# Two feed-forward layers: ScalarE rounds the weights' high halves, GpSimd subtracts for the low halves

**Profile.** How to read it: one execution, slowest core, us unless ns; L and a number is a source line. 1 busy time by engine, 2 the same in 40 slices (tenths; PEclk the granted TensorE clock), 3 DMA queues, 4 the chain that set the end, 5 groups by cost and what they waited for, 6 DMA issues and landing times.

```text
span 659.6 us, 8805 instructions
## 1 busy us (share of the span) xinstructions
PE 620.9 (94%) x3000; PEld 488.3 (74%) x3000; DVE 509.3 (77%) x949; ACT 289.6 (44%) x617; POOL 299.7 (45%) x384
## 2 busy tenths in 40 slices
PE   5798889999997999999999949999999999999995
PEld 2555667777785888888888838888888888888884
DVE  3858886888888777788888677777777777777775
ACT  1766874333334333343333452444454444544442
POOL 3946675999222222256999934222222222222221
PEclk9987999999998999999999988999999999999999
DMA  8868561332000000012233110000010000100001
GB/s 246 226 166 212 157 180 40 97 95 65 0 1 0 1 1 0 1 32 79 82 97 95 57 39 1 0 2 0 1 65 0 1 0 2 65 0 1 0 1 64
DMA packets 42380, 35.83 MB, mean 54 GB/s; under 512 B 14880, under 2 KB 31264, under 8 KB 42336
## 3 DMA queue, kind: packets, MB, share of 16 engines
q1 hardware_dynamic: 42336, 35.27, 18.6%
HBM read 30.93 MB, written 3.15 MB: 52 GB/s over the span
## 4 chain that ended last, share of the span: by engine, by line
PE 28%; DVE 27%; issue 23%; ACT 9%; POOL 6%; DMA 3%; SPq 2%; POOLq 0%; ACTq 0%; DVEq 0%
PE ps L504 12%; POOL g_lo L383 6%; DVE tmp_b L737 6%; DVE tmp_a L733 5%; PE ps L463 4%; PE ps L465 4%; PE ps L464 4%; DVE tmp_b L735 4%; ACT tmp_b L606 4%; DVE g_raw L721 4%; DVE tmp_b L739 3%; ACT tmp_b L604 3%; DMA q_t<-q_t_dram 2%; PE ps L419 2%; PE ps L428 1%
## 5 line engine op out<-in xcount | busy, mean ns | idle before, releaser
L383 POOL TENSOR_TENSOR g_lo<-g_raw,g_hi 128x512 fp32r<-128x512 f32 x95 | 126.5, 1331 | 303.5 <-ACT g_hi L581 286.9
L463 PE MATMUL ps<-x_hi,win_hi 128*128 128x512 f32 x384 | 151.1, 393 | 0.0
L464 PE MATMUL ps<-x_lo,win_hi 128*128 128x512 f32 x384 | 150.5, 392 | 0.0
L465 PE MATMUL ps<-x_hi,win_lo 128*128 128x512 f32 x384 | 150.4, 392 | 0.0
L620 ACT ACTIVATE tmp_a<-tmp_b,bias_two 128x512 f32<-128x512 f32 x48 | 34.8, 725 | 145.8 <-DVE tmp_b L766 145.8
L751 DVE TENSOR_SCALAR tmp_b<-tmp_b 128x512 f32<-128x512 f32 x48 | 51.5, 1073 | 58.9 <-ACT tmp_b L616 58.9
L604 ACT ACTIVATE tmp_b<-tmp_b 128x512 f32<-128x512 f32 x48 | 30.4, 633 | 127.8 <-DVE tmp_b L739 127.8
L504 PE MATMUL ps<-wout_hi,g_hi 128*128 128x512 f32 x188 | 75.4, 401 | 10.9 <-DVE x_lo L713 8.4
L463 PEld LDWEIGHTS ps<-x_hi,win_hi 128*128 128x128 f32 x384 | 72.2, 188 | 16.3
L465 PEld LDWEIGHTS ps<-x_hi,win_lo 128*128 128x128 f32 x384 | 72.1, 188 | 16.3
L464 PEld LDWEIGHTS ps<-x_lo,win_hi 128*128 128x128 f32 x384 | 72.1, 188 | 16.0
(11 more groups left out here) (71 smaller groups left out, 1046.1 us busy)
## 6 DMA issues: line engine op xcount, KB each, us to landing
stage_in<-w_in_dram SPq DMA_DIRECT2D x32, 256.0 KB, 2.6
stage_out<-w_out_dram SPq DMA_DIRECT2D x32, 256.0 KB, 2.6
v_win<-v_dram SPq DMA_DIRECT2D x24, 192.0 KB
k_t<-k_t_dram SPq DMA_DIRECT2D x8, 384.0 KB, 4.6
q_t<-q_t_dram SPq DMA_DIRECT2D x24, 128.0 KB, 3.6
v_rows<-v_dram SPq DMA_DIRECT2D x12, 256.0 KB, 5.4
out_dram<-stage_out SPq DMA_DIRECT2D x6, 256.0 KB, 2.0
out_dram<-stage_in SPq DMA_DIRECT2D x6, 256.0 KB, 2.4
```

The lines of the kernel that those rows point to most:

```text
L383: nc.gpsimd.tensor_tensor(g_lo[m % 3][:], g_raw[m % 2][:], g_hi[m % 3][:].bitcast(F32), ALU.subtract).then_inc(g_lo_done, 1)
L463: nc.tensor.matmul(dst, win_hi[c][:, k, :], x_hi[t][:, k, :], start=(k == 0), stop=False)
L464: nc.tensor.matmul(dst, win_hi[c][:, k, :], x_lo[t][:, k, :], start=False, stop=False)
L465: last = nc.tensor.matmul(dst, win_lo[c][:, k, :], x_hi[t][:, k, :], start=False, stop=(k == KD - 1))
```

**Timings so far.**

| what | value |
|---|---|
| time, median of 3 runs | 660.91 us (660.22 to 661.99) |
| the profiled execution: its time, its span | 661.28 us, 659.6 us |
| busy: TensorE, VectorE, ScalarE, GpSimd | 94%, 77%, 44%, 45% |
| 110 to 120 us: TensorE, VectorE, ScalarE, GpSimd | 9.74, 8.93, 3.10, 8.73 us of 10 |
| 170 to 180 us: the same | 10.00, 8.08, 3.96, 2.23 us of 10 |
| starts of L733 in the chain of waits, later stretch | 312.27 and 318.13 us |
| L733 alone, when nothing else runs beside it | 0.42 to 0.44 us |

**Computes.**

```python
def _moe_ref(x, w_in, w_out) -> np.ndarray:
    h = x @ w_in
    g = h * np.cos(h)
    return (g @ w_out).astype(np.float32)
...
def _moe2_ref(x, w_in, w_out) -> np.ndarray:
    h = x @ w_in
    sp = np.where(h > 20.0, h, np.log1p(np.exp(np.minimum(h, 20.0))))
    g = h * np.tanh(sp)
    return (g @ w_out).astype(np.float32)
...
    attn_out = _attn_ref(**attn_kwargs)
    B, H, S, D = attn_out.shape
    x = np.ascontiguousarray(attn_out.transpose(0, 2, 1, 3)).reshape(B * S, H * D)
    x = _moe_ref(x=x, **moe_kwargs)
    return _moe2_ref(x=x, **moe2_kwargs)
```

**Change tried.** ScalarE makes the high halves of all weight tiles that are split during the first feed-forward layer (the last ten pairs of the first layer's; all of `w_in` and twelve of sixteen tiles of `w_out` of the second's). It does so once a step, after g_hi and before the absolute value. GpSimd waits for them and subtracts. During attention, and for the last four tiles of `w_out`, GpSimd makes both halves as before.

```diff
+    ACT_FROM = NU // 8
+    ACT_OUT_TO = 2 * C - LAG - 1
...
             def split_in(n):
-                if n >= C:
-                    pool.wait_ge(h_mm, STEPS - 2 * C + n + 1)
-                split(n, stage_in, win_in, win_hi, win_lo, win_hi_done, win_split)
+                if n < ACT_FROM:
+                    high_half(n, n + 1, stage_in, win_in, win_hi, win_hi_done)
+                else:
+                    pool.wait_ge(act_win_hi_done, n - ACT_FROM + 1)
+                nc.gpsimd.tensor_tensor(win_lo[n % C][:], stage_in[n % 2][:], win_hi[n % C][:].bitcast(F32),
+                                        ALU.subtract).then_inc(win_split, 1)
...
+            def win_hi_part(n):
+                act.wait_ge(win_in[n % 2], 16 * (n // 2 + 1))
+                if n >= C:
+                    act.wait_ge(h_mm, STEPS - 2 * C + n + 1)
+                nc.scalar.copy(win_hi[n % C][:], stage_in[n % 2][:]).then_inc(act_win_hi_done, 1)
+
+            def wout_hi_part(n):
+                act.wait_ge(wout_in[n % 2], 16 * (n // 2 + 1))
+                if n >= C:
+                    act.wait_ge(y_mm, 4 * (STEPS - 2 * C + n + 1))
+                nc.scalar.copy(wout_hi[n % C][:], stage_out[n % 2][:]).then_inc(act_wout_hi_done, 1)
...
                     copy_finished(n)
+                    if n < C - ACT_FROM:
+                        win_hi_part(ACT_FROM + n)
+                        wout_hi_part(ACT_FROM + n)
+                    if n >= STEPS - C:
+                        win_hi_part(C + n - (STEPS - C))
+                    if n >= STEPS - C + LAG + 1:
+                        wout_hi_part(C + n - (STEPS - C + LAG + 1))
 
                     act.wait_ge(r_ready, n + 1)
```

More of the change, by code:

```diff
@@ L184, in attention_ffn @@
         wout_hi_done = sem("wout_hi_done")
+        act_win_hi_done = sem("act_win_hi_done")
+        act_wout_hi_done = sem("act_wout_hi_done")
         win_split = sem("win_split")
@@ L348, in _, with high_half @@
             nc.gpsimd.memset(bias_halfpi[:], math.pi / 2).then_inc(bias_set, 1)
-            def split(n, stage, staged, hi, lo, hi_done, done):
+            def high_half(n, count, stage, staged, hi, hi_done):
                 pool.wait_ge(staged[n % 2], 16 * (n // 2 + 1))
                 nc.gpsimd.tensor_scalar(hi[n % C][:], stage[n % 2][:], 1.0, 0.0, ALU.mult, ALU.add).then_inc(hi_done, 1)
-                pool.wait_ge(hi_done, n + 1)
-                nc.gpsimd.tensor_tensor(lo[n % C][:], stage[n % 2][:], hi[n % C][:].bitcast(F32),
-                                        ALU.subtract).then_inc(done, 1)
+                pool.wait_ge(hi_done, count)
             def split_in(n):
-                if n >= C:
-                    pool.wait_ge(h_mm, STEPS - 2 * C + n + 1)
-                split(n, stage_in, win_in, win_hi, win_lo, win_hi_done, win_split)
-            def split_out(n):
-                if n >= C:
+                if n < ACT_FROM:
[4 more added lines that the diff above has]
+                                        ALU.subtract).then_inc(win_split, 1)
+            def split_out(n):
+                if n < ACT_FROM:
+                    high_half(n, n + 1, stage_out, wout_in, wout_hi, wout_hi_done)
+                elif n < ACT_OUT_TO:
+                    pool.wait_ge(act_wout_hi_done, n - ACT_FROM + 1)
+                else:
                     pool.wait_ge(y_mm, 4 * (STEPS - 2 * C + n + 1))
-                split(n, stage_out, wout_in, wout_hi, wout_lo, wout_hi_done, wout_split)
+                    high_half(n, n - ACT_OUT_TO + ACT_FROM + 1, stage_out, wout_in, wout_hi, wout_hi_done)
+                nc.gpsimd.tensor_tensor(wout_lo[n % C][:], stage_out[n % 2][:], wout_hi[n % C][:].bitcast(F32),
+                                        ALU.subtract).then_inc(wout_split, 1)
             for u in range(1, NP):
```

**Forecast.** The VectorE and ScalarE loop, not TensorE, was taken to bound the split steps; 3 us early, 4 late and 2 to 3 in single-split steps, less some slack, were taken as 8 us, giving 668.5 us, range 657 to 673.

**After the run.** Run time went up by 1.4%.

| what | before | after |
|---|---|---|
| median time | 661.45 us (660.22 to 663.56) | 671.76 us (669.59 to 673.34) |
| ratio | | 1.0138, 95% interval 1.0105 to 1.0172 |
| span of the profiled execution | 659.6 us | 669.9 us |
| first to last cosine product of the first layer (starts) | 109.60 to 376.14 us | 110.07 to 384.77 us |

The change makes the kernel slower, by 1.4%. Now and then an execution of any kernel is slower than its others by over 1.5%, and the ratios leave those out. A ratio can differ by up to 0.3% from the quotient of the medians.

The account below looks back on a forecast made before the run.

Parts of the forecast that it names:

- the loop of VectorE and ScalarE: While weights are split in the first feed-forward layer: it bounds the kernel, 5.87 us a step against 5.16 without weights.
- GpSimd and VectorE wait for each other's instruction in progress: In the split steps: mutual blocking makes the loop long; win_hi held to 1.06 us, L733 taking 1.27 us.
- The sum for a step: Loop in the split steps: 5.87 - 0.83 + 0.53 + 0.67 = 6.2 us, 0.33 us longer.
- The first term: Range reduction's L733 in the loop: GpSimd idles when it comes, which gives back 0.83 us a step.
- The multiply-and-add ahead of the clamp: L737 in the loop: g_lo starts earlier against it, so it goes from 0.95 to 1.49 us, 0.53 us more.
- the clamp 0.67: L739 in the loop: win_lo comes right behind g_lo, so about 1.4 us instead of 0.73, 0.67 us more.
- the ten early steps: First feed-forward layer from 104 us: the longer loop adds 3 us in all.
- the twelve late ones: Late split steps of the first feed-forward layer: the longer loop adds 4 us in all.
- the single splits: Steps 32 to 35, only w_in split: up to 0.7 us more a step, 2 to 3 us together.
- slack between TensorE and VectorE: Across the first feed-forward layer: it absorbs some of the added time, leaving 8 us.
- The other side: L739 gets in ahead of win_lo, loop falls to TensorE's 5.2 us, kernel near 650 us; faster by over 0.3%: 0.17.

**Why the prediction was right.**

The forecast was 668.5 us within 657 to 673, slower; measured were 671.76 us against 661.45. The main cause: with the rounding of the high halves gone from GpSimd, the subtraction for w_in's low half follows directly on the one for g, and VectorE's clamp, which lies on the loop that sets the pace, waits for it (1.41 us instead of 0.73). A step of that loop went from 5.87 to 6.15 us in the first layer's ten early and twelve late steps, and from 5.48 to about 6.15 us in the steps where only w_in is split. With the same change and GpSimd told to make the low halves only after the clamp, the loop fell to 5.19 us and the kernel to 647.05 us.

Point by point:

- That the loop of VectorE and ScalarE bounds the kernel there, not TensorE: right. With the loop at 6.15 us TensorE waited 4.5 us between 105 and 165 us for the low half of g, where it had waited 0.2 us; with the loop cut to 5.19 us that wait was gone.
- That GpSimd and VectorE wait for each other's instruction in progress: right. With w_in's low half cut into two instructions the clamp fell from 1.41 to 0.85 us and the kernel from 671.8 to 656.3 us, although GpSimd took longer for the pieces.
- The sum for a step was 5.87 - 0.83 + 0.53 + 0.67 = 6.24 us, written as 6.2; measured were 6.15. The first term is the mis-sized one. It is what the range reduction's second instruction gives back when GpSimd no longer holds it, and was taken as 1.27 less 0.44 us. The 1.27 is the chain's figure, without what overlaps the product, and the 0.44 includes that. Like for like it fell from 1.27 to 0.35 us, which is 0.92. The multiply-and-add ahead of the clamp lost 0.54 us (0.95 to 1.49) and the clamp 0.67 (0.73 to 1.40), as forecast.
- Over the layer the forecast had 3 us for the ten early steps, 4 for the twelve late ones and 2 to 3 for the single splits, 9 to 10 in all. The trace has 2.6, 3.2 and 2.4 us, 8.2 in all. With the change in the early stretch alone the first layer grew by 2.6 us, with the late stretch alone by 5.6 us.
- The step that failed: slack between TensorE and VectorE was to absorb some of the loss, 1 to 2 us. It absorbed next to none. TensorE did have work in hand: behind the early stretch it kept to its own 5.5 us a step without a pause while VectorE caught up at 5.18. But VectorE was the one on the path all the way: between 105 and 200 us it waited for nothing but ScalarE's cosine, before and after. At the change of token blocks TensorE stood for 4.07 us (4.16 after) until VectorE had written x_lo, the low half of the finished block, and it resumed 3.04 us late (0.5 us of that from before the first product), and these 3.0 us still stood at step 31. At the end of the layer it waited for x_lo again, 8.4 us before and 10.1 after, and resumed 8.6 us late.
- So the forecast of 8 us for a layer that lost 8.2 is in part luck: a sum that was 1 to 2 us too high, less an absorption that did not take place.
- The rest of the 10.3 us between the two profiled executions lies elsewhere: 0.5 us ahead of the first layer, and 1.5 us in the last twelve matmuls of a kind, 3.06 us before and 4.61 us after in the chains of waits. The second does not follow the change: the same twelve took 4.52 us with the change in the early stretch alone and 3.02 us with it in the late stretch alone. No run ties the first to the change either.
- ScalarE's added copies cost the loop nothing to speak of: with two idle copies a step added to the kernel before, a step took 5.88 us against 5.87, though that kernel's median was 0.4% higher. Its trace has 1.2 us of that in one step at a lower clock, and a kernel with nothing added on ScalarE, only GpSimd's order changed, had much the same there (6.84 us against 6.99); the rest stays open.
- The other side, the loop falling to 5.2 us, called TensorE's pace, and the kernel to 650 us: that end exists, but only with GpSimd told to wait for the clamp (5.19 us, 647.05 us). And 5.2 us is not TensorE's pace. It is the loop's own when GpSimd is out of its way. TensorE's is 5.5 us a step: from step 20 to 30 VectorE runs at 5.53 us and waits 1.2 us a step for it, and in the free steps of the early stretch, where VectorE took 5.18 us, TensorE still took 5.49 to 5.59. This touched the alternative and the slack, not the sum for a step.

**What to carry to other kernels.**

When two engines block each other by whole instructions, taking work off the one that looks idle shifts when its remaining long instructions meet the busy one's, and that can cost more than the work saved. Line up the two timelines over one step of the loop and ask, for each instruction on the path, which one of the other engine will be in progress when it is issued. Then place the other engine's long instructions, with a wait or in smaller pieces, where the path runs on a third engine: here one wait turned a change of +1.4% into -2.2%. And before counting on slack, look at what the next synchronisation point waits for: work that one engine has done ahead is worth nothing if it must stop there for the slower one.

**What the runs showed of the hardware.**

- A VectorE instruction on SBUF data issued while GpSimd works on SBUF data ended 0.3 us (clamp, 0.43 us alone) or 0.56 us (two SBUF inputs) after the GpSimd instruction in progress; its recorded duration includes the wait. Instructions that read one input from PSUM kept 0.69 us throughout, also beside GpSimd's subtraction for g.
- When both engines had instructions queued they took turns: GpSimd's next instruction came in between two VectorE instructions that stood 0.02 us apart. That is why the clamp waits for the subtraction of w_in's low half, though VectorE had just been served.
- Cutting a GpSimd instruction of 1.75 us into two of 2.08 us together let VectorE in between, and took 0.54 us off a step.
- The granted clock fell behind a pause of TensorE (1.00 is the upper of its two levels, 2.4 GHz; what lies below is a mean with the lower one, 1.2 GHz). In the window of 205 to 215 us, in which TensorE's pause of 4.1 us at the change of token blocks ends, it was 0.83 in the kernel before and 0.66 both with the idle copies and with GpSimd's order alone changed; the step behind the change of blocks took 5.79, 6.99 and 6.84 us. So with pauses of the same length it varies, and no run shows why. With the low halves after the clamp the pause was 0.73 us, TensorE was busy for 9.27 of 10 us, and the clock stayed at 1.00; the step took 5.17 us.
